# The first MLP product with its high-half passes in front of its low-half passes

## The edit

In step 0 alone the eight passes that read x's high halves are made first, for all four k. Then TensorE waits for the low halves, and makes the four passes that read them. The wait in front of the step is for the high halves only. The other steps are as they were. On VectorE the low-half subtraction leaves `sum_up` and becomes a function of its own, `x_low`: unit 1's four sums now come after the low half of block 0, and in front of those of blocks 1, 2 and 3. For the later units the order is unchanged.

```diff
@@ up_product @@
-                for k in range(KB):
-                    passes = split_passes(w_hi[i], w_lo[i], x_blocks(HI, k, blocks), x_blocks(LO, k, blocks))
-                    for j, (a, m) in enumerate(passes):
-                        mm = e.matmul(h, a[:, fb, P * k:P * (k + 1)], m, start=(k == 0 and j == 0), stop=(k == KB - 1 and j == 2))
+                if n == 0:
+
+                    for k in range(KB):
+                        for j, a in enumerate((w_hi[i], w_lo[i])):
+                            e.matmul(h, a[:, fb, P * k:P * (k + 1)], x_blocks(HI, k, blocks), start=(k == 0 and j == 0), stop=False)
+                    e.wait_ge(x_lo, MLP_TILES[0][1])
+                    for k in range(KB):
+                        mm = e.matmul(h, w_hi[i][:, fb, P * k:P * (k + 1)], x_blocks(LO, k, blocks), start=False, stop=(k == KB - 1))
+                else:
+                    for k in range(KB):
+                        passes = split_passes(w_hi[i], w_lo[i], x_blocks(HI, k, blocks), x_blocks(LO, k, blocks))
+                        for j, (a, m) in enumerate(passes):
+                            mm = e.matmul(h, a[:, fb, P * k:P * (k + 1)], m, start=(k == 0 and j == 0), stop=(k == KB - 1 and j == 2))
                 mm.then_inc(h_done, 1)
@@ tensor_program @@
-                if f == 0:
+                if n == 0:
+                    e.wait_ge(x_hi, MLP_TILES[0][1])
+                elif f == 0:
                     e.wait_ge(x_lo, sum(MLP_TILES[tile]))
@@ vector_program @@
+            def x_low(b):
+                e.wait_ge(x_hi, b + 1)
+                e.tensor_tensor(x[:, b, LO], x_full[:, b, LO], x[:, b, HI].bitcast(F32), ALU.subtract).then_inc(x_lo, 1)
+
             def sum_up(unit):
...
-                for pair in range(WINS // 2):
-                    b = UNIT // XB * unit + pair
-                    e.wait_ge(x_hi, b + 1)
-                    e.tensor_tensor(x[:, b, LO], x_full[:, b, LO], x[:, b, HI].bitcast(F32), ALU.subtract).then_inc(x_lo, 1)
...
             sum_up(0)
+            x_low(0)
             sum_up(1)
+            x_low(1)
+            x_low(2)
+            x_low(3)
```

More of the change, by code:

```diff
@@ L992, in vector_program @@
                         sum_up(unit)
+                        x_low(2 * unit)
+                        x_low(2 * unit + 1)
                 for unit, stage in later_units(n):
```

## The program it belongs to

```python
# attention, batch 2, 8 heads, 576 positions, head size 64, factor 4
q_d, k_d, v_d = means of q, k, v over each 4 neighbours
out_up    = repeat(softmax_attention(q_d, k_d, v_d), 4)          # pooled part
out_local = banded softmax attention(q, k, v), |i - j| < 4       # local part
x = (out_up + out_local) as 1152 tokens x 512
# MLP
h = x @ w_in                    # 512 -> 2048
g = s * max(h, 0) ** 2 + b
x = g @ w_out                   # 2048 -> 512
# four experts of 1024, weighted by domain_probs over their sum
out = sum over e of p[:, e:e+1] * (max(x @ w1[e], 0) @ w2[e])
```

## Where the time went without the edit

| | before |
|---|---|
| time, median of 3 | 664.55 us (664.54 to 666.46) |
| the profiled execution | 664.37 us, its span 662.1 us |
| PE busy | 646.2 us (98%) |
| DVE, ACT, POOL busy | 197.1, 190.2, 141.5 us |
| the chain that ended last, PE's share | 95% |
| granted TensorE clock, 26 to 28 us | 1.00 |
| 28 to 29 us | 0.91 |
| 29 to 32 us, each microsecond | 0.50 |
| 32 to 33 us | 0.88 |
| 33 to 34 us, and 34 to 40 us | 1.00 |

### One profiled run, no edit

The page is one execution under the profiler, slowest core; times in us unless marked ns, Lnnn a source line. Parts: engine busy times, 40 slices in busy tenths (PEclk is TensorE's granted clock), DMA queues, the critical chain, the costliest instruction groups (busy, mean ns, idle before and its releaser), DMA issues.

```text
span 662.1 us, 10464 instructions
## 1 busy us (share of the span) xinstructions
PE 646.2 (98%) x4556; PEld 599.9 (91%) x4556; DVE 197.1 (30%) x369; ACT 190.2 (29%) x392; POOL 141.5 (21%) x127
## 2 busy tenths in 40 slices
PE   4799999999999999999999999999999999999998
PEld 3699999999999999999999999999999999999996
DVE  6465653534332223121212121212121212121212
ACT  3766454343332353122211122211122211111110
POOL 4575560010000362233310133310122320000000
PEclk9899999999999999999999999999999999999999
DMA  9694410000003333000033000033000000000001
GB/s 292 250 308 146 92 37 24 26 30 1 2 0 128 128 128 127 1 1 0 1 128 127 1 1 0 1 128 124 4 1 0 1 1 0 1 25 23 24 26 48
DMA packets 8576, 39.47 MB, mean 60 GB/s; under 512 B 1084, under 2 KB 1212, under 8 KB 5444
## 3 DMA queue, kind: packets, MB, share of 16 engines
q1 hardware_dynamic: 8388, 38.70, 17.1%
q10 hardware_dynamic: 144, 0.12, 0.1%
HBM read 36.45 MB, written 2.36 MB: 59 GB/s over the span
## 4 chain that ended last, share of the span: by engine, by line
PE 95%; DVE 2%; ACT 1%; DMA 1%; issue 0%; SPq 0%; DVEq 0%; ACTq 0%
PE banks L557 46%; PE banks L600 30%; PE banks L577 14%; PE banks L475 1%; PE banks L488 1%; PE banks L526 1%; PE banks L538 1%; PE banks L497 1%; PE banks L504 1%; DMA q_in<-q_dram 1%; DVE x L910 0%; DVE x L924 0%; PE banks L513 0%; ACT g_hi L816 0%; DVE banks L934 0%
## 5 line engine op out<-in xcount | busy, mean ns | idle before, releaser
L557 PE MATMUL banks<-x,w_hi 128*128 128x384 f32 x1152 | 299.3, 341 | 3.9 <-DVE x L910 3.5
L557 PEld LDWEIGHTS banks<-x,w_hi 128*128 128x128 f32 x1152 | 210.8, 189 | 13.5 <-issue 4.5
L557 PE MATMUL banks<-x,w_lo 128*128 128x384 f32 x576 | 196.1, 340 | 0.0
L1068 POOL TENSOR_TENSOR w_lo<-w_raw,w_hi 128x512 fp32r<-128x512 f32 x86 | 110.5, 1290 | 348.9 <-ACT w_hi L698 348.6
L1016 DVE SCALAR_TENSOR_TENSOR g_lo<-banks,g_hi 128x384 fp32r<-128x384 f32 x96 | 53.6, 558 | 322.4 <-ACT g_hi L834 322.4
L834 ACT ACTIVATE g_hi<-banks 128x384 fp32r<-128x384 f32 x96 | 47.3, 492 | 324.9 <-PE banks L557 322.5
L600 PE MATMUL banks<-w_lo,g_hi 128*128 128x512 f32 x288 | 114.0, 396 | 0.0
L600 PE MATMUL banks<-w_hi,g_hi 128*128 128x512 f32 x288 | 113.7, 395 | 0.0
L600 PE MATMUL banks<-w_hi,g_lo 128*128 128x512 f32 x288 | 111.9, 388 | 0.0
L557 PEld LDWEIGHTS banks<-x,w_lo 128*128 128x128 f32 x576 | 108.7, 189 | 0.0
L600 PEld LDWEIGHTS banks<-w_hi,g_lo 128*128 128x128 f32 x288 | 54.1, 188 | 12.9
(11 more groups left out here) (76 smaller groups left out, 313.2 us busy)
## 6 DMA issues: line engine op xcount, KB each, us to landing
w_raw<-w_dram SPq DMA_DIRECT2D x16, 1024.0 KB
w_raw<-w_in_dram SPq DMA_DIRECT2D x3, 1024.0 KB
w_raw<-w_out_dram SPq DMA_DIRECT2D x3, 1024.0 KB
v_buf<-vwin_dram SPq DMA_DIRECT2D x12, 216.0 KB
q_in<-q_dram SPq DMA_DIRECT2D x6, 384.0 KB, 5.8
out_dram<-acc SPq DMA_DIRECT2D x9, 256.0 KB, 2.0
v_tok<-vtok_dram SPq DMA_DIRECT2D x1, 1280.0 KB, 8.6
k_all<-k_dram SPq DMA_DIRECT2D x3, 396.0 KB, 4.9
```

The source lines that it names most:

```text
L557: mm = e.matmul(h, a[:, fb, P * k:P * (k + 1)], m, start=(k == 0 and j == 0), stop=(k == KB - 1 and j == 2))
L1068: e.tensor_tensor(w_lo[i][:, fb, :], w_raw[i][:, fb, :], w_hi[i][:, fb, :].bitcast(F32), ALU.subtract).then_inc(w_lo_pool, 1)
```

## Expected

From the MLP's first step on TensorE was taken to hardly stop, so its start and clock set the time: 664.55 - 1.2 (start) - 1.7 (clock) + 0.1 (new waiting), about 661.8 us, range 661.1 to 663.6.

## Measured

New time over old: 0.9977, so close to no change.

The changed kernel took 662.93 us, median of 14 runs (662.44 to 664.73), beside 664.43 us for the kernel before (14 runs, 663.35 to 666.69): a ratio of 0.9977, 95% interval 0.9966 to 0.9987, or about 1.5 us less. Run once more beside the kernel before, it was 663.51 us (11 runs) to 664.73 us (21 runs): 0.9982, interval 0.9973 to 0.9990.

The account below looks back on a forecast made before the run.

Parts of the forecast that it names:

- the start, 1.2 us earlier, by a pause of about 2.4 us and not 3.54: Before the MLP's first step: TensorE, released by block 3's high half, starts near 27.6 us, 1.2 us earlier.
- up to 0.2 us of new waiting: Inside step 0: the eight high passes cover most of three remaining low halves, leaving at most 0.2 us of waiting.
- the gain of the first step reaches the end: From the MLP's first step on, TensorE hardly stops, so what that step gains should reach the end.
- 0.6 us for unit 1's earlier sums: On VectorE: with only block 0's low half in front, unit 1's sums start about 0.6 us earlier.
- more likely than not that the clock stays at 2.4 GHz: After the pause before step 0: about 2.4 us of idling likely leaves the clock at 2.4 GHz, saving 1.7 us.
- the clock's term: The 1.7 us that the 1.2 GHz stretch after TensorE's idle time cost, counted as saved in the likeliest case.
- the band of 0.3% that had been given the smaller chance: Whole kernel: time within 0.3% of before, chance 0.35, against 0.62 for faster by over 0.3%.
- The slower outcome that was named: Clock still falls, low-half wait splits step 0, later weight splits return the start: about 666.3 us; chance of slower 0.03.

Follow-up runs that it names:

- TensorE's part alone: The changed kernel with VectorE's order put back to that of the kernel before: 662.92 us, ratio 0.9978 to the kernel before.
- changed, again: The changed kernel, unmodified, run once more beside the kernel before on one chip: 663.51 us, ratio 0.9982.
- VectorE's part alone: The kernel before with only VectorE's changed order, TensorE's passes and wait as before: 665.13 us, ratio 1.0008.
- all low halves behind the sums: The changed kernel with block 0's low half also put behind unit 1's sums: 663.15 us, ratio 0.9984 to the kernel before.
- before, pause filled: The kernel before with 17 extra matmuls in TensorE's pause in front of step 0: 664.38 us, ratio 0.9998.
- changed, pause filled: The changed kernel with 13 extra matmuls in TensorE's pause in front of step 0: 663.44 us, ratio 0.9986 to the kernel before.

## Looking back

### Why the prediction was half right: an earlier start, and a clock that fell all the same

**The main cause.** The changed kernel is 1.2 to 1.5 us faster because TensorE no longer waits for x's last low halves before the MLP's first step. With only this part of the change the kernel took 662.92 us beside 664.66 us, a ratio of 0.9978, and the full change has 0.9977 and 0.9982. With only VectorE's new order it took 665.13 us beside 664.73 us, 1.0008 with an interval of 0.9997 to 1.0019. The reorder of VectorE doesn't pay by itself, since it makes the high halves early and leaves the last low half late: in that run the high halves were complete at 27.70 us and the low halves at 28.76 us.

**A step of the prediction that held in one trace of two: the start, 1.2 us earlier, by a pause of about 2.4 us and not 3.54.** In two traces of the changed kernel step 0 began at 27.79 and 27.59 us, against 28.77 us: 0.98 and 1.18 us. The pause in front of it was 3.00 and 2.44 us, so it was 0.54 and 1.10 us shorter. The other 0.44 us of the first trace came from TensorE ending its attention work earlier, which the change doesn't touch. With TensorE's part alone the one trace has a pause of 3.55 us. The low halves ended 2.1 and 1.55 us before the passes that read them, where up to 0.2 us of new waiting had been allowed. That much room owes something to the low clock, at which a pass came every 0.32 us. That the gain of the first step reaches the end also held, and very exactly. From the first pass of step 1 to the end of the span it is 627.7 or 627.8 us in all eight traces, whatever was done before it:

| kernel | step 0 starts | step 1 starts | between | span |
|---|---|---|---|---|
| before | 28.77 | 34.43 | 5.66 | 662.1 |
| changed | 27.79 | 34.26 | 6.47 | 662.0 |
| changed, again | 27.59 | 34.29 | 6.70 | 662.0 |
| TensorE's part alone | 28.32 | 34.80 | 6.48 | 662.5 |
| VectorE's part alone | 29.02 | 34.67 | 5.65 | 662.4 |
| all low halves behind the sums | 29.60 | 35.83 | 6.23 | 663.6 |
| before, pause filled | 29.29 | 33.32 | 4.03 | 661.0 |
| changed, pause filled | 29.98 | 34.95 | 4.97 | 662.7 |

**The step that was mis-sized: 0.6 us for unit 1's earlier sums.** It took block 0's low half to be done by the time the sums' input was there. In the trace of before the two low halves took 1.53 us together, 1.06 us of it the first, which ended 0.22 us after that input: even there only 0.4 us was to be had. VectorE's subtraction for a low half reads two operands from SBUF, the on-chip memory, and where GpSimd's weight split (it makes a weight's low half, from two SBUF operands too) was running at its start, it ended, in four traces, 0.41 or 0.42 us after the split did: split ended 25.42, 25.50, 25.25 and 25.67 us, subtraction ended 25.83, 25.91, 25.66 and 26.09 us, in the kernel before, the changed one, its second trace and with VectorE's part alone. Its duration ran from 0.97 to 1.52 us by that, against 0.56 us undisturbed. The sums, which read one operand from PSUM (the matmul's result memory) and one from SBUF, took 0.34 to 0.36 us each with GpSimd at work beside them or not. So the sums began 0.67 us after their input in one trace of the changed kernel and 0.10 us after it in the other, as GpSimd's split happened to end. The Trainium skill, "SBUF — State Buffer", section "Who interferes with whom", says that a VectorE instruction with two SBUF inputs contends with a GpSimd instruction that reads SBUF, that the shared ports are an exclusive lock, and that the order of issue decides who blocks. These traces agree, with the 0.41 us behind the split's end as their number. With that subtraction moved behind the sums too, they began 0.11 us after their input, no sooner than in the better trace of the changed kernel, and the median (663.15 us, ratio 0.9984) shows no further gain.

**The step that failed: "more likely than not that the clock stays at 2.4 GHz", worth 1.7 us.** It rested on one pause of 1.98 us, ahead of this one, after which the clock was still at 1.00. The clock stayed at full speed in 1 of 25 runs of the changed kernel. That run took 662.80 us, no less than the 8 of the same series with 3.4 us of low clock (median 662.77 us), so even there the 1.7 us did not show. The kernel's shortened pause was 3.00 us in one trace and 2.44 us in the other, and the clock fell in both. In the changed kernel with 13 extra matmuls in its pause, 1.32 us of them followed by a pause of 2.02 us, it fell as well (0.65 of full speed over 28 to 30 us). How long after the start of a pause it falls isn't fixed either: it fell 1.8 us after TensorE's last matmul in the changed kernel's trace, 3.6 us after it in the trace of before. And with the low halves all behind the sums the clock was low from 24.2 us on, before the pause had begun. In the traces the price had the right size. At full clock, in the kernel before with its pause filled, step 0 and what lies before step 1 took 4.03 us, with 3.4 us at 1.2 GHz 5.66 us, 1.63 us more, and with 6.8 us at 1.2 GHz, of which 5.6 to 6.1 us lie behind the start of step 0, 6.47 and 6.70 us, 2.4 to 2.7 us more.

**Why 1.2 to 1.5 us was measured, with the clock's term at nothing.** Between runs of the same mean clock the change is worth 0.6 to 0.9 us: 663.95 to 663.36 us and 665.03 to 664.12 us on one chip. The rest goes with how often the low clock lasts 6.8 us or more instead of 3.4 us (a mean clock of 0.995 or less against 0.997). That was so in 36 of 55 runs of the kernel before and in 9 of 25 of the changed kernel, and between these two groups the time of either differs by 0.8 to 1.6 us. As an estimate that is a difference of shares of 0.29, times 0.8 to 1.6 us, or 0.2 to 0.5 us; with the 0.6 to 0.9 us it comes to 0.8 to 1.4 us, where the means of the runs differ by 1.2 and 1.4 us. In the profiled pair this went the other way: the changed kernel was met by the long stretch and the kernel before by the short one, so 0.98 us of earlier start became 0.17 us at step 1 and 0.1 us at the end. The Trainium skill, "TensorE: Matmul & The Clock Gate", section "What's actually happening", says that the activity monitor runs freely and isn't reset when a kernel starts, so that the same kernel meets it at different points. That each kernel here, without a change to it, has executions with different lengths of low clock fits this. That the shorter pause is what made the long stretch rarer fits the counts, also those with VectorE's part alone (7 of 11 in the long group) and with TensorE's part alone (2 of 11), but no run set the one without the other, so it is argued and not shown.

**The sum.** 664.55 - 1.2 - 1.7 + 0.1 gave 661.8 us, a gain of 2.8 us. Without the clock's term the forecast had 663.4 us. Measured were 662.93 and 663.51 us, near the second figure: the gain is 0.2%, inside the band of 0.3% that had been given the smaller chance. That it comes so near is in part luck: the earlier start gave less than its 1.2 us between runs of one clock, and the shares of the longer low clock, which no term had, made up much of what was missing. The slower outcome that was named, about 666.3 us, did not come; the changed kernel's slowest run was 664.76 us.

### What to carry to other kernels

When a product is made in passes over high and low halves, only the first passes need to be released early; put the passes that read what is ready last at the end, with their own wait, and check in the trace that this wait is already met. Putting work of a producer engine in another order pays only if the consumer's wait changes with it: running each part alone told them apart here. Compare starts by the pause in front of them, since the work before it can end earlier or later by itself: by 0.4 us in these traces. And before a clock's recovery is counted as a gain, count in how many executions the clock really stayed up, since one pause that was survived says little about the next.

### What the runs showed that was not expected

- The time from step 1 to the end was 627.7 to 627.8 us in eight traces of seven kernels, so what differs between their spans arises in the first 36 us: in the length of the low clock, and in stops of TensorE. Outside the span there is scatter too: the device time was 1.75 to 2.73 us longer than the span.
- Among those stops is one on "issue", in the same place of the pooled product of unit 0 (line 526): 0.45 us in the kernel before, 0.89 and 1.00 us in the changed kernel, 0.66 and 0.35 us with TensorE's or VectorE's part alone, 1.72 us in the kernel with all low halves behind the sums. Extra matmuls in the pause met another such stop after the sixth, of 0.90 and 2.02 us. Each of these eight stops ended 2.4 to 2.7 us after a 16 KB packet of the DMA queue of kind "instruction" had started, so TensorE may have been waiting for its own instructions; no run tried that.
- Filling a pause to hold the clock can cost what it gives: the clock stayed at 1.00 in 8 of 12 runs of the changed kernel with a filled pause, and the time was 663.44 us, no better than the 662.93 us without.
